# Moving ScalarE's squares of the last tile's output within a chunk pair

**Trace summary.** One profiled execution on the slowest core, in us unless ns is written; L12 is line 12 of the kernel. 1 busy time (PEld: TensorE's weight loads), 2 busy tenths in 40 slices (PEclk: granted clock), 3 DMA queues, 4 the chain that ended last, 5 costly groups with the idle time before them and its releaser, 6 DMA issues.

```text
span 1132.1 us, 18824 instructions
## 1 busy us (share of the span) xinstructions
PE 1124.3 (99%) x6510; PEld 1003.4 (89%) x6510; DVE 846.1 (75%) x1372; ACT 697.9 (62%) x1116; POOL 336.5 (30%) x289
## 2 busy tenths in 40 slices
PE   9999999999999999999999999999999999999999
PEld 8899988988999989899888888888888888888898
DVE  6897888888888788888856666666667676676753
ACT  6777888788888788888745444343444444444433
POOL 0040474574354344343362010102101021010120
PEclk9999999999999999999999999999999999999999
DMA  9610111122111111111121100000000000100000
GB/s 362 249 53 1 29 60 57 29 66 57 29 38 29 30 37 28 28 38 29 29 103 29 56 19 20 19 19 20 32 21 19 19 19 19 37 19 14 19 12 23
DMA packets 26452, 51.45 MB, mean 45 GB/s; under 512 B 5497, under 2 KB 7697, under 8 KB 26001
## 3 DMA queue, kind: packets, MB, share of 16 engines
q1 hardware_dynamic: 25808, 50.09, 13.6%
q10 hardware_dynamic: 576, 0.52, 0.1%
HBM read 38.23 MB, written 12.37 MB: 45 GB/s over the span
## 4 chain that ended last, share of the span: by engine, by line
PE 82%; DVE 10%; ACT 5%; issue 3%; ACTq 0%; DVEq 0%; POOL 0%; POOLq 0%
PE bank L1121 16%; PE bank L1122 16%; PE bank L1123 16%; PE y_psum L1264 8%; PE y_psum L1266 8%; PE y_psum L1265 8%; PE bank L1128 4%; DVE right_lo L1013 3%; ACT right_hi L622 2%; PE y_psum L1121 1%; PE y_psum L1122 1%; PE y_psum L1123 1%; DVE right_sum L966 1%; DVE right_sum L964 1%; DVE right_sum L962 1%
## 5 line engine op out<-in xcount | busy, mean ns | idle before, releaser
L1013 DVE TENSOR_TENSOR right_lo<-right_sum,right_hi 128x1024 fp32r<-128x1024 f32 x148 | 196.7, 1329 | 50.4 <-ACT right_hi L622 26.8
L1097 DVE TENSOR_TENSOR right_raw<-bank,act_out 128x512 f32<-128x512 f32 x120 | 82.8, 691 | 126.5 <-PE bank L1123 123.5
L1264 PE MATMUL y_psum<-right_hi,left_hi 128*128 128x256 f32 x592 | 168.0, 284 | 3.6 <-DVE m_copy L976 3.6
L1265 PE MATMUL y_psum<-right_lo,left_hi 128*128 128x256 f32 x592 | 167.5, 283 | 0.0
L1266 PE MATMUL y_psum<-right_hi,left_lo 128*128 128x256 f32 x592 | 167.5, 283 | 0.0
L1121 PE MATMUL bank<-x_hi,w_hi 128*128 128x512 f32 (+1 forms) x384 | 148.8, 388 | 0.0
L1122 PE MATMUL bank<-x_lo,w_hi 128*128 128x512 f32 (+1 forms) x384 | 148.7, 387 | 0.0
L1123 PE MATMUL bank<-x_hi,w_lo 128*128 128x512 f32 (+1 forms) x384 | 147.7, 385 | 0.0
L800 ACT ACTIVATE act_out<-bank 128x512 f32<-128x512 f32 x120 | 71.3, 595 | 118.2 <-PE bank L1123 118.2
L426 POOL TENSOR_TENSOR x_lo<-x_raw,x_hi 128x512 fp32r<-128x512 f32 (+1 forms) x48 | 63.3, 1340 | 247.0 <-ACT x_hi L579 245.8
L622 ACT ACTIVATE right_hi<-right_sum 128x1024 fp32r<-128x1024 f32 x88 | 93.3, 1061 | 55.0 <-DVE right_sum L966 48.7
(11 more groups left out here) (165 smaller groups left out, 2628.5 us busy)
## 6 DMA issues: line engine op xcount, KB each, us to landing
x_raw<-vT SPq DMA_DIRECT2D x11, 512.0 KB, 3.6
normalised_x<-y SPq DMA_DIRECT2D x11, 512.0 KB, 2.7
x_raw<-normalised_x SPq DMA_DIRECT2D x11, 512.0 KB, 3.7
outT<-y SPq DMA_DIRECT2D x11, 512.0 KB, 2.7
qk_raw<-q SPq DMA_DIRECT2D x9, 512.0 KB, 8.8
qk_raw<-k SPq DMA_DIRECT2D x9, 512.0 KB, 10.0
rinv<-norm_row SPq DMA_DIRECT2D x11, 256.0 KB, 4.3
win_raw<-w_in SPq DMA_DIRECT2D x4, 512.0 KB, 11.1
```

The lines of the kernel that those rows point to most:

```text
L1013: dve.tensor_tensor(right_lo[:, slot, RAW:, :], right_sum[:, slot, :, :], f32(right_hi[:, slot, RAW:, :]), ALU.subtract).then_inc(hidden_l ...
L1097: dve.tensor_tensor(raw, halves(bank[2 * k + 1][:, :]), halves(act_out[:, k, :]), ALU.mult).then_inc(hidden_done, 1)
L1264: pe.matmul(out, left[0], right[0], start=start, stop=False, skip_group_check=True)
L1265: pe.matmul(out, left[0], right[1], start=False, stop=False, skip_group_check=True)
```

**Starting point.**

- time, median of 3: 1135.1 us (1134.89 to 1135.24)
- the profiled execution's own time: 1133.93 us
- its span: 1132.1 us
- PE (TensorE) busy: 1124.3 us, 99%
- DVE (VectorE) busy: 846.1 us, 75%
- ACT (ScalarE) busy: 697.9 us, 62%
- POOL (GpSimd) busy: 336.5 us, 30%
- chain that ended last: PE 82%, DVE 10%, ACT 5%, issue 3%
- granted TensorE clock: 1.00 of full speed

**Task.**

```python
a = softmax over k-channels of (kn.T @ qn) / tau      # q, k, v: 6016 x 256
x = v @ a
h = np.maximum(x @ w_in, 0.0)                          # 256 -> 2048
y = h * h @ w_out                                      # 2048 -> 256
rms = np.sqrt(np.mean(y * y, axis=-1, keepdims=True) + 1e-06)
xn = y / rms * rms_g
g = xn @ w_gate; val = xn @ w_val                      # 256 -> 1536
out = (g / (1 + np.exp(-g)) * val) @ w_out2            # 1536 -> 256
```

**Modification.**

`y_square` becomes two functions. At p = 3 the square of the lower 64 partitions goes behind the pair's second ReLU and the splits of `raw_high1`; the two squares of the upper 64 partitions go behind `sums_high1`. At p = 4 `ss_high` goes from ahead of the pair's second ReLU to behind `raw_high1`. The one call outside the pairs, in the second stage's first tile, keeps its place and order.

```diff
-            def y_square(t):
+            def y_square_lower(t):
                 w = width1(t)
                 ...
                 act.activation(y_sq[0:HALF, :, 0:w], y[0:HALF, :, 0:w], ACT.Square).then_inc(y_squared, 1)
+            def y_square_upper(t):
+                w = width1(t)
                 for c in range(DC):
                     act.activation(upper_sq[c][:, 0:w], y[HALF:P, c, 0:w], ACT.Square).then_inc(y_squared, 1)
...
                 act.activation(right_raw[:, B12, :], act_out[:, 0, HALF_TILE:TILE], ACT.Square).then_inc(quarter_squared, 1)
-                if p == 3:
-                    y_square(t - 1)
-                if p == 4:
-                    ss_high(t - 1)
                 act.wait_ge(pre_ready, s + 2)
...
                 elif p == 1:
                     m_out1(t - 1)
+                if p == 3:
+                    y_square_lower(t - 1)
+                if p == 4:
+                    ss_high(t - 1)
                 if p == 5:
                     row_copy(t - 1)
                 if p == 6:
                     root(t - 1)
                 sums_high1(s, n, slot)
+                if p == 3:
+                    y_square_upper(t - 1)
                 if p == 1:
                     x_high(TILE, t + 1, 1 - buf)
```

More of the change, by code:

```diff
@@ L779, in whole2 @@
                         if f == 3:
-                            y_square(TILES - 1)
+                            y_square_lower(TILES - 1)
+                            y_square_upper(TILES - 1)
                         if f == 5:
```

**Forecast.** The prediction took TensorE, busy for 99% of the span, to bound the kernel. It summed 1135.1 + 2.0 (ScalarE and VectorE's chain) + 0.7 (GpSimd and VectorE collisions) = 1137.8 us, range 1134.7 to 1140.3.

**Effect.** Slower: a run takes 0.61% more time than it did.

| kernel | median us | range | ratio to before, 95% interval |
|---|---|---|---|
| before | 1134.99 (4 runs) | 1134.76 to 1135.24 | |
| changed | 1142.04 (4 runs) | 1140.66 to 1143.38 | 1.0061 [1.0049, 1.0073] |

The account below looks back on a forecast made before the run.

Parts of the forecast that it names:

- TensorE's 3.6 us of waits: First stage, tiles 2 to 5: four waits of TensorE for VectorE's late copy of the last tile's products, bounding any gain.
- slower the likeliest case: Whole kernel: chance 0.53 of slower by over 0.2%, 0.38 of within 0.2%, 0.09 of faster by over 0.2%.
- the 2.0 us along ScalarE and VectorE: First stage, tiles with waits and tile 1: loss on the chain from moved squares and rounding, +2.0 us in all.
- 0.7 us of collisions: GpSimd's adds some 2.5 us later, its work meeting VectorE's wide subtractions elsewhere: estimated loss 0.7 us in all.
- Tiles past the fifth: Later tiles and the second stage: claimed to run at TensorE's own pace with nothing to give.
- The path to follow: From p = 3 of the tile before, through ScalarE's p = 4 ReLUs and VectorE, to the copy at 188.44 us.
- released by TensorE at 156.60 us: p = 3: ScalarE's rounding of the sums waits for TensorE after 1.13 us idle, so squares ahead are off the path.
- The forecast's rival: p = 3: TensorE's release not firm, VectorE's earlier sums carry through, half the waits vanish, 1133.3 us; no separate chance given.
- Net +0.53 us a tile in three tiles, +0.4 in tile 1: Upper squares add 1.05 us at p = 3, the squares' sum's rounding leaves 0.52 at p = 4; tile 1's squares are narrower.

**Why the forecast had the direction and missed the path and the size.**

The main cause: the change puts the two squares of the upper half of `y` behind ScalarE's rounding of the sums at p = 3. With only these two squares put ahead of that rounding the kernel took 1.0004 [0.9994, 1.0013] of the time before, against 1.0061 for the whole change. Most of the loss goes a long way round, and that way is open because the change also moves the rounding of the squares' sum (`ss_high`, p = 4). GpSimd's `x_lo`, the low part of the next tile's x, ends late. SyncE, which takes its program in order, holds the small transfer of the row of sums behind the x load that waits for `x_lo`. ScalarE waits for that row at p = 6, 13.0 us in ten tiles, up to 2.95 us, where it never waited before. With the x load issued behind the small transfers, and nothing else altered, the ratio was 1.0023 [1.0013, 1.0033]; the same edit to the kernel before gave 1.0000 [0.9990, 1.0009]. So about 4.3 of the 7 us are this route. The other 2.6 us are the squares' place: with `ss_high` alone moved and the x load behind the small transfers, the ratio was 0.9994 [0.9984, 1.0004].

It takes both moves for the large loss by this route. With `ss_high` alone moved ScalarE waited for the row too, 10.8 us in nine tiles, and the kernel took 1.0013 [1.0003, 1.0022]; with the upper squares put ahead it still waited 8.0 us in eight tiles, none over 1.5 us, at no measurable cost. With `ss_high` put back and the squares left moved there was no such wait, but ScalarE waited 19.1 us for GpSimd's adds and the ratio was 1.0192 [1.0175, 1.0209].

The forecast was 1137.8 us, range 1134.7 to 1140.3; 1142.04 us were measured. Point by point:

- *Nothing to gain beyond TensorE's 3.6 us of waits, and slower the likeliest case.* This held: no kernel with a part of the change ran measurably faster than before. But the direction came out right partly by luck. Of the two terms from which it was worked out, the 2.0 us along ScalarE and VectorE came to about nothing over tiles 2 to 4 and 0.7 us of collisions were some 1.5; the rest came by a path without a term.
- *Tiles past the fifth run at TensorE's pace and have nothing to give.* True of a gain, but the forecast then left them out of the loss as well, and put the wait of the next point at nothing. This is the step that failed. 4.5 us of the profiled loss of 6.8 came up from tile 6 to 9, where VectorE's shift against the kernel before jumped at each of ScalarE's waits for the row of sums: 1.46 to 4.30 us in tile 6, 3.72 to 5.08 in tile 7, 5.58 to 7.17 in tile 8. Past tile 9 ScalarE's waits of 1.4 to 1.6 us were indeed absorbed, and TensorE's step stayed at 42.31 us.
- *The path to follow is that of ScalarE and VectorE.* The forecast moved GpSimd's work 2.5 us later and asked only what it would collide with, not who waits for its end. In tile 6 `x_lo` ended 3.0 us later than the run's shift of 1.8 us explains, and besides TensorE, SyncE's next x load waits for it. Behind that load stood a 2 KB transfer for which ScalarE waits; it took 3.07 us for 1.16, and ScalarE sat idle for 2.95 us.
- *The rounding of the sums at p = 3 is released by TensorE at 156.60 us, so earlier sums of VectorE bring nothing.* Wrong. The instruction waits for two things: VectorE's last sum of that pair, which had ended at 156.48 us, and TensorE's products of p = 1 (`hidden_used` of s - 2), whose last matmul had ended at 152.68:

```profile
152.40 0.28 PE L1266 MATMUL y_psum<-right_hi,left_lo 128*128 128x256 f32 x1
```

  So VectorE released it, and the 0.12 us from the sum's end are the usual gap (161.53 to 161.65 at p = 4 of the same tile). The profile had put the wait down to a later product of TensorE, which ended at nearly the same moment and moves the same semaphore. In the changed kernel the instruction ran at 158.01 us, VectorE named as releaser; the copy of the last tile's products had shifted by 1.76 us, so it came 0.35 us earlier than that shift. In tile 6 VectorE's subtraction at p = 3 came 0.91 us nearer (shift 1.84 to 0.93). The forecast's rival had this premise right, but not the gain that it drew from it.
- *Net +0.53 us a tile in three tiles, +0.4 in tile 1.* Mis-sized, as the earlier sums at p = 3 were left out. In tile 3 the shift of VectorE's subtraction at p = 4 grew from 1.79 (p = 2) to 2.09 us, +0.30, and to 2.35 at p = 5 behind a weight piece that took 1.65 us for 1.26; but the subtraction of p = 5, which had taken 2.32 us beside GpSimd's weight pieces, took 1.77, and at the next copy of products the shift was 1.78 again. Three tiles: nothing. In tile 6 the shift fell from 1.84 (p = 2) to 1.59 us at p = 4, so up to there the change is a small gain. In tile 1 the subtraction of p = 4 started 0.38 us late, no more than the one of p = 2 ahead of the moved squares (0.37).
- *Collisions of VectorE and GpSimd, +0.7 us in all.* Real, but larger, and in one place. The subtraction of p = 4 in tile 1, timeline of VectorE, before and changed:

```profile
119.67 1.23 DVE L1013 TENSOR_TENSOR right_lo<-right_sum,right_hi 128x1024 fp32r<-128x1024 f32 x1 [0.35 <-ACT right_hi L622]
120.81 1.28 DVE L936 TENSOR_SCALAR wv_hi<-piece_raw,constants 128x768 fp32r<-128x768 f32 x1
```

```profile
120.05 2.31 DVE L1021 TENSOR_TENSOR right_lo<-right_sum,right_hi 128x1024 fp32r<-128x1024 f32 x1 [0.35 <-ACT right_hi L622]
122.28 1.65 DVE L944 TENSOR_SCALAR wv_hi<-piece_raw,constants 128x768 fp32r<-128x768 f32 x1
```

  1.08 + 0.37 = 1.45 us, beside `x_lo` on GpSimd, which ran from 119.97 to 123.51 in the changed kernel and took 3.54 us there for 2.56 before. Between tiles 1 and 2 TensorE lost 1.59 us, and 1.55 still with the x load behind the small transfers. That the collision is most of it is read from the traces; no run took the collision alone away. With `ss_high` alone moved the same subtraction took 2.29 us and the step from tile 1 to 2 was 0.98 us longer; with the x load behind the small transfers as well it was 1.00 us longer, yet that kernel was not slower than before (0.9994), as its way from tile 2 to 6 was 2.3 us shorter (170.64 us for 172.90). So such a loss in tile 1 need not reach the end. The Trainium skill's page "SBUF — State Buffer", section "Who interferes with whom", says that a VectorE instruction with two SBUF inputs contends with a GpSimd instruction that reads SBUF, and calls this contention an exclusive lock. The durations agree: 2.31 for 1.23 us on one side, 3.54 for 2.56 us on the other.

What stays open: why tiles 6 to 9 pass on so much of ScalarE's lateness while tiles 10 and 11 pass on none. 3.1 of the 4.5 us come up in the step from tile 7 to 8, which holds the turn of the program's loop, and there TensorE waits 0.35, 1.56 and 0.65 us (403.02, 407.64, 409.97) behind VectorE and ScalarE. From the start of ScalarE's rounding to its next ReLU the turn takes 3.7 us before (389.43 to 393.10) and 4.65 us in the changed kernel (394.51 to 399.16). In the four runs with a part of the change that leave `ss_high` at its late place the same step was longer than before too, by 0.6 to 1.6 us. That there is least room at the turn fits this, but no run changed the loop. The 0.9 us wait ahead of all changed code is not explained either; in the six other runs it was 0 to 0.6 us.

**What to carry to other kernels.**

An instruction moved into an engine's idle time is not free if another engine's result hangs on it: follow each later result to all its readers, and for a DMA issuer to everything that stands behind it in its program. Put small transfers that a compute engine waits for ahead of large prefetches that wait for a buffer. A releaser named in a profile is firm only if the other candidate ended clearly earlier than the usual gap; where two ended together, count in the program which of the semaphore's steps the instruction waits for.

**What the runs showed of the hardware.**

A 2 KB transfer behind a 512 KB one on the same issuer came back in 3.07 us (341.14 to 344.21); with no large one just ahead it took 1.15 to 1.16 us (tile 6, with the x load behind it and before the change). This agrees with the Trainium skill's "DMA: Bandwidth & Descriptors", section "Queues, rings and completion order", by which each DMA engine takes its descriptors in ring order; no run separates that order from the mere sharing of engines. The second leg varied in the changed kernel: 3.18 us in tile 6, 1.57 us in tile 5. In tile 6 one packet of 16 KB of the queue that the profile marks as instruction fell into it, in tile 5 none; from the DMA view of the changed kernel, 344 to 348 us (packets, MB, share of 16 engines):

```profile
q8 instruction: 1, 0.02, 1.5%
```

That this packet is the cause is not shown. If it is, 1.6 of the 2.95 us that ScalarE waited in tile 6 of the profiled run come from it and not from the order of SyncE's queue.
